# One PSUM tile for the attention scores in place of two, two tiles for the transposed probabilities in place of one

## The diff under test

The four banks of scores become two, and the two banks of transposed probabilities become four. A score tile now waits for `row_max` of the tile directly before it, where it waited for the one two tiles before; a transpose waits for `low_probs` of two tiles before, where it waited for the tile directly before (tile 3 is read by ACT and not by DVE, hence the special case on `AWAY`).

```diff
-        ps_s = ps("ps_s", [2, 2, 512], att)
-        ps_t = ps("ps_t", [2, 512], att)
+        ps_s = ps("ps_s", [2, 512], att)
+        ps_t = ps("ps_t", [2, 2, 512], att)
...
-                if not (first(i, s) and t < 2):
-                    pe.wait_ge(mx_ok, h * QT + t - 1)
+                if not (first(i, s) and t == 0):
+                    pe.wait_ge(mx_ok, h * QT + t)
...
-                    if t == AWAY + 1:
-                        pe.wait_ge(pth_ok, 2 * n - 1 + o)
-                    elif not (first(i, s) and t == 0):
-                        pe.wait_ge(ptl_ok, lows(2 * i + s, t) - 1 + o)
-                    elif o == 0:
+                    if t == AWAY + 2:
+                        pe.wait_ge(pth_ok, 2 * n - 3 + o)
+                    elif not (first(i, s) and t < 2):
+                        pe.wait_ge(ptl_ok, lows(2 * i + s, t - 2) + 1 + o)
+                    elif t == 0 and o == 0:
                         pe.wait_ge(r_ok, 2)
...
-                    pe.wait_ge(mx_ok, HEADS * QT - 1 + f // 3)
+                    pe.wait_ge(mx_ok, HEADS * QT)
+                    if f == 3:
+                        pe.wait_ge(ptl_ok, lows(HEADS, 0))
```

More of the change, by code:

```diff
@@ L425, in scores @@
                     pe.wait_ge(spread[s], DIST * i + DIST)
-                if not (first(i, s) and t < 2):
-                    pe.wait_ge(mx_ok, h * QT + t - 1)
+                if not (first(i, s) and t == 0):
+                    pe.wait_ge(mx_ok, h * QT + t)
                 for o in range(2):
                     for m, (x, y) in enumerate(((qb, kb), (qa, ka))):
-                        z = mm(ps_s[:, t % 2, o, 0:HALF], x[:, s, t * P:(t + 1) * P], y[:, s, half_cols[o]],
+                        z = mm(ps_s[:, o, 0:HALF], x[:, s, t * P:(t + 1) * P], y[:, s, half_cols[o]],
                                start=m == 0, stop=m == 1)
@@ L437, in transpose_probs @@
                 for o in range(2):
-                    if t == AWAY + 1:
-                        pe.wait_ge(pth_ok, 2 * n - 1 + o)
-                    elif not (first(i, s) and t == 0):
-                        pe.wait_ge(ptl_ok, lows(2 * i + s, t) - 1 + o)
-                    elif o == 0:
+                    if t == AWAY + 2:
[3 more added lines that the diff above has]
+                    elif t == 0 and o == 0:
                         pe.wait_ge(r_ok, 2)
                     for kt in range(OT):
-                        z = tr(ps_t[:, o, kt * P:(kt + 1) * P], prob[:, t % 3, (o * OT + kt) * P:(o * OT + kt + 1) * P],
+                        z = tr(ps_t[:, t % 2, o, kt * P:(kt + 1) * P], prob[:, t % 3, (o * OT + kt) * P:(o * OT + kt + 1) * P],
                                ident)
@@ L475, in prologue @@
                 for n in range(2):
-                    bit_sums(0, 1, n, ps_t[:, 0, :])
+                    bit_sums(0, 1, n, ps_t[:, 0, 0, :])
                 for t in range(3):
@@ L504, in head_tail @@
                 for c in range(2):
-                    spread_inverse(PAIRS - 1, c, ps_t[:, c, :])
+                    spread_inverse(PAIRS - 1, c, ps_t[:, 1, c, :])
             def hidden(layer, c, f):
@@ L606, in high_probs @@
                     dst = y_f[:, o, :] if t == AWAY else of_tile(pt_hi, t)[:, o, :]
-                    fn(dst, ps_t[:, o, 0:HALF], ACT.Copy).then_inc(pth_ok, 1)
+                    fn(dst, ps_t[:, t % 2, o, 0:HALF], ACT.Copy).then_inc(pth_ok, 1)
             def out_part(i, s, c):
@@ L781, in row_max @@
                     dve.wait_ge(t_ok, 2 * n - 4)
-                nc.vector.tensor_scalar(prob[:, t % 3, :].rearrange("p (o k) -> p o k", o=2), ps_s[:, t % 2, :, 0:HALF],
+                nc.vector.tensor_scalar(prob[:, t % 3, :].rearrange("p (o k) -> p o k", o=2), ps_s[:, :, 0:HALF],
                                         MASKED, FAR, ALU.min, ALU.min,
@@ L796, in low_probs @@
                     dve.wait_ge(pth_ok, 2 * ((2 * i + s) * QT + t) + o + 1)
-                    tt(of_tile(pt_lo, t)[:, o, :], ps_t[:, o, 0:HALF], of_tile(pt_hi, t)[:, o, :].bitcast(F32),
+                    tt(of_tile(pt_lo, t)[:, o, :], ps_t[:, t % 2, o, 0:HALF], of_tile(pt_hi, t)[:, o, :].bitcast(F32),
                        ALU.subtract).then_inc(ptl_ok, 1)
@@ L838, in prologue @@
                 bucket_bits(0, 0)
-                bucket_bits(0, 1, ps_t[:, 0, :])
+                bucket_bits(0, 1, ps_t[:, 0, 0, :])
                 row_max(0, 0, 0)
@@ L862, in head_tail @@
                 out_sum(PAIRS - 1, 1, 0)
-                normalise(PAIRS - 1, 0, ps_t[:, 0, :])
+                normalise(PAIRS - 1, 0, ps_t[:, 1, 0, :])
             def clamp(c, f):
@@ L897, in step @@
                     out_sum(PAIRS - 1, 1, 1)
-                    normalise(PAIRS - 1, 1, ps_t[:, 1, :])
+                    normalise(PAIRS - 1, 1, ps_t[:, 1, 1, :])
                 if w is not None:
```

## What the kernel has to compute

```python
# q, k, v: (2, 8, 768, 64); x: (1536, 512); two MoE-like layers 512 -> 2048 -> 512
mask = q_bucket[:, :, :, None] == k_bucket[:, :, None, :]     # 6 hash bits each
scores = scale * np.matmul(q, k.transpose(0, 1, 3, 2))
scores = np.where(mask, scores, -1000000000.0)
scores = scores - np.max(scores, axis=-1, keepdims=True)
attn = np.exp(scores)
attn = attn / (np.sum(attn, axis=-1, keepdims=True) + 1e-09)
x = np.matmul(attn, v)          # then tokens x 512
h = x @ w_in;  g = h * tanh(softplus(h));        x = g @ w_out
h = x @ w_in2; g = P(h) / (Q(h) + 1e-6);         out = g @ w_out2
```

## Baseline

| | before |
|---|---|
| median of 3 runs | 828.07 us (828.0 to 828.39) |
| the profiled execution, its own time | 828.5 us |
| its span | 826.7 us |
| busy over the span: PE, DVE, ACT, POOL | 776.2, 743.5, 615.3, 618.8 us |
| busy from 60 to 340 us (280 us): PE, DVE, ACT, POOL | 264.68, 252.87, 223.80, 200.41 us |
| granted TensorE clock from 60 to 340 us | 1.00 of full speed |

### Profiler output for the unedited kernel

How to read it: one execution, slowest core, us unless ns; L and a number is a source line. 1 busy time by engine, 2 the same in 40 slices (tenths; PEclk the granted TensorE clock), 3 DMA queues, 4 the chain that set the end, 5 groups by cost and what they waited for, 6 DMA issues and landing times.

```text
span 826.7 us, 14973 instructions
## 1 busy us (share of the span) xinstructions
PE 776.2 (94%) x4368; PEld 726.1 (88%) x4368; DVE 743.5 (90%) x863; ACT 615.3 (74%) x1249; POOL 618.8 (75%) x576
## 2 busy tenths in 40 slices
PE   1799999999999889999999999999899999999997
PEld 1799888988988888999999999987788999999995
DVE  2688998989986999999889889999999999998996
ACT  1588888888886776867576666788778778777774
POOL 3446776676653899999879879989987777776775
PEclk8799999999999999999999999999999999999999
DMA  7456647547340133000000002322201001001001
GB/s 190 110 126 154 162 93 176 145 110 180 80 113 1 39 114 103 1 1 1 2 0 0 0 1 64 90 64 65 77 1 39 1 1 38 0 0 38 0 0 39
DMA packets 35929, 50.00 MB, mean 60 GB/s; under 512 B 4144, under 2 KB 20656, under 8 KB 35888
## 3 DMA queue, kind: packets, MB, share of 16 engines
q1 hardware_dynamic: 35888, 49.50, 23.2%
HBM read 26.29 MB, written 3.15 MB: 36 GB/s over the span
## 4 chain that ended last, share of the span: by engine, by line
PE 35%; POOL 15%; DVE 12%; issue 3%; ACT 2%; POOLq 0%; DVEq 0%; ACTq 0%
DVE t_d L889 7%; PE bank L531 6%; PE bank L532 6%; PE bank L530 6%; POOL t_g L1017 4%; POOL t_u L1014 4%; POOL g_lo L1034 3%; PE bank L557 3%; PE bank L559 3%; PE bank L558 3%; PE bank L565 3%; PE bank L567 3%; PE bank L566 3%; POOL w_b L1051 2%; DVE t_g L892 2%
## 5 line engine op out<-in xcount | busy, mean ns | idle before, releaser
L1034 POOL TENSOR_TENSOR g_lo<-t_g,g_hi 128x384 fp32r<-128x384 f32 x128 | 132.3, 1033 | 71.7 <-ACT g_hi L702 71.7
L879 DVE RECIPROCAL t_d<-t_d 128x384 f32<-128x384 f32 x64 | 162.6, 2541 | 6.5 <-ACT t_d L681 6.4
L889 DVE RECIPROCAL t_d<-t_d 128x384 f32<-128x384 f32 x64 | 162.4, 2538 | 1.3 <-POOL t_d L1026 1.3
L782 DVE TENSOR_SCALAR_CACHE_REDUCE prob<-ps_s 128x768 f32<-128x768 f32 x96 | 91.5, 953 | 21.3 <-PE ps_s L430 19.8
L595 ACT ACTIVATE prob<-prob,nmax 128x768 f32<-128x768 f32 x96 | 90.2, 940 | 26.0 <-DVE prob L782 25.7
L532 PE MATMUL bank<-x_hi,w_b 128*128 (+1 forms) x320 | 107.9, 337 | 0.0
L702 ACT ACTIVATE g_hi<-t_g 128x384 fp32r<-128x384 f32 x128 | 66.8, 522 | 55.2 <-DVE t_g L892 52.9
L531 PE MATMUL bank<-x_lo,w_b 128*128 (+1 forms) x320 | 107.9, 337 | 0.0
L530 PE MATMUL bank<-x_hi,w_b 128*128 (+1 forms) x320 | 107.8, 337 | 0.0
L797 DVE TENSOR_TENSOR pt_lo<-ps_t,pt_hi 128x384 fp32r<-128x384 f32 x160 | 81.4, 550 | 11.8 <-ACT pt_hi L607 11.1
L1017 POOL TENSOR_TENSOR t_g<-t_h,t_u 128x384 f32<-128x384 f32 x64 | 84.1, 1315 | 9.2
(11 more groups left out here) (124 smaller groups left out, 2312.5 us busy)
## 6 DMA issues: line engine op xcount, KB each, us to landing
w_raw<-moe_w_in_dram SPq DMA_DIRECT2D x32, 256.0 KB, 2.7
w_raw<-moe_w_out_dram SPq DMA_DIRECT2D x32, 256.0 KB, 2.6
q_raw<-q_dram SPq DMA_DIRECT2D x8, 384.0 KB, 4.3
k_raw<-k_dram SPq DMA_DIRECT2D x8, 384.0 KB, 4.7
v_raw<-v_dram SPq DMA_DIRECT2D x8, 384.0 KB, 4.1
qb<-q_hi SPq DMA_DIRECT2D x16, 192.0 KB
qa<-q_hi SPq DMA_DIRECT2D x16, 192.0 KB
qb<-q_lo SPq DMA_DIRECT2D x16, 192.0 KB
```

What stands on the lines that cost most here:

```text
L782: nc.vector.tensor_scalar(prob[:, t % 3, :].rearrange("p (o k) -> p o k", o=2), ps_s[:, t % 2, :, 0:HALF], MASKED, FAR, ALU.min, ALU.min, ...
L879: nc.vector.reciprocal(t_d[:, j, :], t_d[:, j, :]).then_inc(rc_ok, 1)
L889: nc.vector.reciprocal(t_d[:, j, :], t_d[:, j, :]).then_inc(rc_ok, 1)
L1034: tt(g_lo[:, f % 4, :], t_g[:, f % 2, :], g_hi[:, f % 4, :].bitcast(F32), ALU.subtract).then_inc(gl_ok, 1)
```

## A guess before measuring

The prediction took PE to bound the attention part, with DVE close behind. New score waits of 10.3 us less the removed 4.8 us gave 5.5 us more, 833.6 us, range 829.0 to 839.0.

## On the chip

The kernel now needs 1.2% more time.

| | before | after |
|---|---|---|
| median | 828.16 us (828.00 to 828.39, 4 runs) | 837.75 us (837.34 to 838.21, 4 runs) |
| ratio to before | | 1.0116 (95% interval 1.0100 to 1.0132) |
| the profiled execution, its own time | 828.5 us | 837.53 us |
| its span | 826.7 us | 835.7 us |
| PE, DVE busy from 180 to 220 us | 38.85, 36.17 us of 40 | 36.96, 35.50 us of 40 |

The changed kernel is 9.6 us slower. All of it arises ahead of the first layer. The first hidden tile is read by DVE at 260.3 us before and at 269.5 us after, 9.2 us later, and from there to the end both take the same (826.7 - 260.3 = 566.4 us, 835.7 - 269.5 = 566.2 us).

The account below looks back on a forecast made before the run.

Parts of the forecast that it names:

- the term for the opening: First head, up to VectorE's first sum of output halves: the prediction names no cost there; its change acts in attention only.
- The scores wait for the row extremes in steps 0 and 3: Attention, only transposes between score tiles: PE stands 0.61, 0.51 and 0.17 us, 1.3 us a pair, 10.3 us over 8 pairs.
- whatever makes PE stand still there is nearly all paid: Attention, 60 to 340 us: PE, busy 264.68 us of 280, bounds the time, so its standing still costs nearly its full length.
- In steps 1, 2, 4 and 5 the extremes are ready in time: Attention: the product with v lies between two score tiles, so the scores were forecast no wait in these steps.
- The transposes' wait of 4.8 us goes, and is gained: Attention: PE's seven waits of transposes for the low part of the tile before vanish; the whole 4.8 us is taken off.

## Looking back

### Why the prediction was right or wrong

The prediction was 833.6 us with a range of 829 to 839; the kernel took 837.75 us against 828.16. The direction and the kind of cause (TensorE waits for VectorE) were right; where the wait costs, and the term for the opening, were not.

The main cause of the outcome is the tighter wait: each score tile waits until VectorE has read the one directly before. With that wait put alone into the kernel before, its PSUM tiles untouched, the kernel took 837.62 us, the same as the changed one. Of the 9.6 us, 9.2 us show in the two traces ahead of the first layer: 4.0 us in the opening (the first head, up to VectorE's first sum of output halves, which starts at 47.4 us in place of 43.4 us) and 5.2 us from there to the first layer.

- *The scores wait for the row extremes in steps 0 and 3, where only the transposes lie between two score tiles: 1.3 us in a pair, 10.3 us in all.* The waits are there, two of 0.5 us in a pair, but the term took them for a loss of their full length ("whatever makes PE stand still there is nearly all paid"), and they are not. With the wait on these tiles alone (and not in the first head) it took 830.55 us, 2.4 us more, and a pair 0.20 us more, though TensorE stood 5.4 us in the new waits: its old waits for VectorE shrank by 4.2 us meanwhile. VectorE took up the delay, by a wait for ScalarE that became 0.45 us shorter and a row inverse that became 0.25 us shorter: over one such wait, its stretch was 12.46 us before and 12.47 us with it.
- *In steps 1, 2, 4 and 5 the extremes are ready in time.* This step failed. With the wait on these tiles alone the kernel took 832.57 us, and with it on the single tile that is formed in step 5, 832.02 us, 3.7 us over the kernel before on that chip. VectorE comes to step 5 late, behind the row inverses (the reciprocals of the row sums). Before, the scores ran under the reading of the tile before; now reading, scores and the next reading follow one another, 2.16 us in place of 1.82 us, on an engine that was busy throughout there. The row to see it in was the 0.74 us that the transposes waited for VectorE right behind: it told that VectorE was late at this place, whatever TensorE was to do. Doing the inverses a step later in the changed kernel brought it from 837.75 to 835.15 us. Part of that lateness comes from GpSimd: the first row inverse takes 1.26 to 1.29 us in the odd heads of the kernel before, always ending just behind a GpSimd operation, and 0.16 us where nothing runs beside it, as in the kernel with the inverses a step later. How the 2.6 us split between the order and this shorter time is open.
- *The transposes' wait of 4.8 us goes, and is gained.* It was moved, not removed. The scores one place ahead wait for the same late VectorE (0.73 us in step 5) and the transposes follow at once. The kernel with the tighter wait and without the second tile for the transposed probabilities is as fast as the one with it, to 0.1 us: here that tile is worth nothing.
- *Nothing was put down for the opening.* It is 4.0 us of the 9.6. The first three score tiles have no other work between them; they go back and forth between TensorE and VectorE, 2.7 us each, where they used to run on, and with these gaps the granted clock stayed at 1.2 GHz nearly up to 34 us, where it had risen by 30 us. With the second score tile of the first head alone put into a spare tile the changed kernel took 834.56 us, 3.2 us less. The Trainium skill's page "Perfetto Trace Analysis", section "Optimizing Tensor Performance", advises that independent groups of matmuls rotate through different PSUM banks, so that the reading of one overlaps the next; the opening shows what it is worth where there is nothing else to overlap, 3.2 us for one tile.

The whole forecast, 5.5 us more, lies near the 5.2 us that the trace shows behind the opening (9.2 us less 4.0 us), but by luck, as errors cancel: too much for steps 0 and 3, nothing for step 5, and a gain that did not come. The first layer, which waits for all banks, lost and gained nothing (566.4 and 566.2 us from its first tile to the end).

What stays open: how the 5.2 us split between the steps when all the waits stand together, since the parts tried alone add to more (2.4 + 4.4 = 6.8 us), and how much of the opening's 4.0 us is the clock alone, which no run took apart. That moving the GpSimd operation away from the row inverse would win back part of the loss was not tried.

### What to carry to other kernels

Before a double buffer is given up, look for the places where its consumer comes late, not only for the places where its producer comes early: an engine that waits briefly elsewhere can absorb a delay, and one with no idle time in a stretch passes it on. Look also at why the consumer is late: a small instruction with a long record may end only behind another engine's, as the row inverse did here (0.16 us alone, up to 1.29 us beside GpSimd). A wait in the profile that the change removes may only move to the instruction ahead of it, if both wait for the same late engine; ask what else that engine still has to release. And price the opening and the end by themselves: with nothing between the tiles, a single buffer costs a full go-and-return for each.

### What the runs showed of the hardware that was not expected

The time that TensorE stands still in new waits says little of what is lost, even where it is busy 94% of the time: 5.4 us in 14 places (waits in steps 0 and 3 alone) went with 2.4 us more, 6.0 us in 7 places (the wait in step 5 alone) with 3.7 us more. The old waits have to be counted too. Those for VectorE on the transposes and on the product with v went from 7.6 us to 3.4 us in the first kernel and to 4.6 us in the second, which leaves 1.2 and 3.0 us net.

VectorE's row inverse, 128 x 6 elements in SBUF, has no length of its own while GpSimd works. In the kernel before, the changed one and the three with the wait on some of the tiles, all 56 of them between 60 and 232 us end 0.01 to 0.04 us behind a GpSimd `TENSOR_TENSOR` that was already running, and take 0.48 to 1.29 us. In the kernel that does them a step later no GpSimd instruction runs beside the 11 in the same stretch, and each takes 0.16 or 0.17 us. VectorE's reading of a score tile from PSUM takes 0.94 to 0.96 us with or without GpSimd beside it.

In the opening, TensorE's idle gaps of 1.06 us between bursts of 1.6 us went with a granted clock of 0.50 up to 32 us and 0.53 from there to 34 us, against 1.00 from 30 us where the same matmuls ran without a gap. From the start of one score tile to that of the next, with its reading between them, it took 2.03 us at the full clock (35.37 to 37.40 us in the changed kernel) and 2.7 us at the half clock. The recorded clock can miss the lower level: in the kernel with the tighter wait alone it reads 1.00 from 15 us on, though the score matmuls of the opening started 0.32 us apart up to 34 us, as at the half clock in the changed kernel, and 0.17 us apart at the full one.
